# Attention scores on quarters of TensorE instead of its full array

**Trace summary.** The page is one execution under the profiler, slowest core; times in us unless marked ns, Lnnn a source line. Parts: engine busy times, 40 slices in busy tenths (PEclk is TensorE's granted clock), DMA queues, the critical chain, the costliest instruction groups (busy, mean ns, idle before and its releaser), DMA issues.

```text
span 1643.8 us, 22353 instructions
## 1 busy us (share of the span) xinstructions
PE 1634.6 (99%) x8154; PEld 1399.9 (85%) x8154; DVE 884.3 (54%) x1415; ACT 651.9 (40%) x1206; POOL 244.5 (15%) x373
## 2 busy tenths in 40 slices
PE   8999999999999999999999999999999999999999
PEld 7888888888888888888888898898898998988998
DVE  8666464464644646444344666456456456456443
ACT  4432222222222222222345656446445445445443
POOL 3603011020120120200125651000000000000000
PEclk9999999999999999999999999999999999999999
DMA  9423232132232223311314535544544544544541
GB/s 223 111 62 99 55 97 68 35 109 64 79 80 68 70 63 92 84 56 41 113 51 169 196 141 167 173 122 130 178 122 129 184 116 125 189 116 119 159 114 65
DMA packets 179981, 182.25 MB, mean 111 GB/s; under 512 B 87648, under 2 KB 112096, under 8 KB 179872
## 3 DMA queue, kind: packets, MB, share of 16 engines
q1 hardware_dynamic: 174352, 162.73, 35.0%
q0 software_dynamic: 5520, 18.09, 3.0%
HBM read 136.18 MB, written 44.56 MB: 110 GB/s over the span
## 4 chain that ended last, share of the span: by engine, by line
PE 98%; DVE 1%; ACT 0%; DMA 0%; POOL 0%; issue 0%; SPq 0%; ACTq 0%
PE h_banks L775 8%; PE h_banks L776 8%; PE h_banks L780 8%; PE y_banks L794 8%; PE y_banks L796 8%; PE y_banks L795 8%; PE h_banks L828 7%; PE h_banks L829 7%; PE h_banks L831 7%; PE y_banks L856 5%; PE y_banks L854 5%; PE y_banks L858 5%; PE a_banks L854 3%; PE a_banks L856 3%; PE a_banks L858 3%; PE a_banks L717 2%
## 5 line engine op out<-in xcount | busy, mean ns | idle before, releaser
L1244 ACT ACTIVATE act_buf<-h_banks 128x512 f32<-128x512 f32 x144 | 86.1, 598 | 416.8 <-PE h_banks L780 416.8
L1010 DVE TENSOR_TENSOR act_buf<-h_banks,act_buf 128x512 f32<-128x512 f32 x144 | 99.4, 691 | 273.2 <-ACT act_buf L1244 273.2
L775 PE MATMUL h_banks<-x_hi,wi_hi 128*128 128x512 f32 x576 | 229.9, 399 | 0.0
L828 PE MATMUL h_banks<-c_hi,w_ring 128*128 128x384 f32 x672 | 225.8, 336 | 0.0
L829 PE MATMUL h_banks<-c_hi,w_ring 128*128 128x384 f32 x672 | 225.2, 335 | 0.0
L794 PE MATMUL y_banks<-g_hi,wo_hi 128*128 128x512 f32 x576 | 225.1, 391 | 0.0
L776 PE MATMUL h_banks<-x_hi,wi_lo 128*128 128x512 f32 x576 | 224.9, 390 | 0.0
L796 PE MATMUL y_banks<-g_hi,wo_lo 128*128 128x512 f32 x576 | 224.2, 389 | 0.0
L795 PE MATMUL y_banks<-g_lo,wo_hi 128*128 128x512 f32 x576 | 224.2, 389 | 0.0
L831 PE MATMUL h_banks<-c_lo,w_ring 128*128 128x384 f32 x672 | 170.6, 334 | 0.0
L1094 DVE SCALAR_TENSOR_TENSOR r<-h,r 128x384 f32<-128x384 f32 x144 | 86.0, 597 | 128.4 <-ACT r L1311 128.4
(11 more groups left out here) (183 smaller groups left out, 2589.3 us busy)
## 6 DMA issues: line engine op xcount, KB each, us to landing
w_ring<-w_sums SPq DMA_DIRECT2D x280, 256.0 KB, 2.6
w_sums<-w_ring SPq DMA_DIRECT2D x56, 256.0 KB, 2.0
p_scratch<-ring SPq DMA_DIRECT2D x28, 384.0 KB, 2.4
x_raw<-x_scratch SPq DMA_DIRECT2D x6, 1536.0 KB, 8.1
x_scratch<-y_buf POOLq DMA_DIRECT2D x32, 256.0 KB, 2.7
ring<-in_q SPq DMA_DIRECT2D x496, 16.0 KB, 1.9
ring<-in_moe_w_out SPq DMA_DIRECT2D x29, 256.0 KB
y_buf<-p_scratch SPq DMA_DIRECT2D x56, 128.0 KB
```

Source lines behind the costliest of these rows:

```text
L775: e.matmul(bank, wi_hi[:, f, c, :], x_hi[:, n % 2, c, :], start=c == 0, stop=False)
L828: e.matmul(bank, w[:, 0, c, :], c_hi[:, r, c, :], start=opens and c == 0, stop=False, skip_group_check=True)
```

**Old kernel.**

| what | value |
|---|---|
| median of three runs | 1645.75 us |
| the profiled execution's time, its span | 1645.57 us, 1643.8 us |
| granted TensorE clock | 1.0 of full speed |
| PE, PEld busy | 99%, 85% of the span |
| DVE, ACT, POOL busy | 54%, 40%, 15% |
| scores' matmuls (L717), records in the page's numbering | x296 on a_banks, 20.6 to 772.9 us |
| distance between the starts of 512-column matmuls near 154 us | 0.23 us |

**Reference program.**

```python
# q, k, v: (8, 8, 576, 64); w_in: (512, 2048); w_out: (2048, 512), for each of two layers
k_p = k.reshape(B, H, Sp, pool, D).mean(axis=3)          # pool = 8, Sp = 72
v_p = v.reshape(B, H, Sp, pool, D).mean(axis=3)
scores = scale * np.matmul(q, k_p.transpose(0, 1, 3, 2))
scores = scores - np.max(scores, axis=-1, keepdims=True)
attn = np.exp(scores)
attn = attn / (np.sum(attn, axis=-1, keepdims=True) + 1e-09)
attn_out = np.matmul(attn, v_p)
x = attn_out.transpose(0, 2, 1, 3).reshape(B * S, H * D)  # 4608 x 512
h = x @ w_in1;  x = (h - np.tanh(h)) @ w_out1
h = x @ w_in2;  out = np.where(h >= 1, h, np.where(h <= -1, 0, (h + 1) ** 2 / 4)) @ w_out2
```

**Patch.** From tile 4 on a tile's scores are formed by 16 matmuls: one head (64 of the array's rows) by 64 tokens (64 of its columns), with 72 columns of keys and without the zeros of the block diagonal. Even heads go to bank 0 and odd heads to bank 1 of the pair, where before heads 0 to 3 went to bank 0 and heads 4 to 7 to bank 1. The division writes the heads back in their old order.

```diff
+        def squares_of(t):
+            return [(row, (t * P + row) // S) for row in range(0, P, D)]
+
+        def heads_of(t, x):
+            return x.rearrange("p (h i) s -> p i h s", i=2) if t >= TPB else x.rearrange("p (i h) s -> p i h s", i=2)
...
                 e.wait_ge(s_kT, 2 * (tile_halves(t)[-1][0] + 1))
+                if t >= TPB:
+                    for m in range(PAIRS):
+                        for row, b in squares_of(t):
+                            for par in range(2):
+                                rows = slice(par * D, (par + 1) * D)
+                                i = e.matmul(banks[row:row + D, par, m * SP:(m + 1) * SP],
+                                             qT[rows, 0, m * P + row:m * P + row + D], kT[rows, b % 2, m, par, :],
+                                             start=True, stop=True)
+                    i.then_inc(s_sc, 1)
+                    return
                 for m in range(PAIRS):
...
-                e.tensor_tensor(e3.rearrange("p (i h) s -> p i h s", i=2), both,
+                e.tensor_tensor(heads_of(t, e3), both,
                                 halves.unsqueeze(3).to_broadcast([P, 2, HH, SP]), ALU.mult).then_inc(s_prob, 1)
```

**Forecast.** TensorE was taken to bound the kernel: 1.27 us of its queue for 0.88, 0.39 us in each of 28 tiles, adds 11 us and gives 1657, lowered to 1655 us for some overlap of four; range 1640 to 1676.

**Effect.** The edit hardly moved the run time (-0.24%).

The changed kernel takes 1641.55 us (median of ten runs) against 1645.94 for the kernel before; the ratio is 0.9976 with a 95% interval of 0.9968 to 0.9984, so it is faster by 0.24%, some 4 us. A second set of runs of both, taken later, gave 1641.5 against 1645.53 us, ratio 0.9978 (0.9968 to 0.9988). TensorE still holds the chain.

A forecast was written before the change was run, and what follows sets the result against it.

The forecast's parts named there:

- the rival case: Scores' block: all four quarters run at once, 0.79 us a block, about 5 us saved, 1641 us; no chance of its own.
- the mechanism that the forecast was built on: Scores' block: two records at once, 0.96 us of streaming, plus 0.31 us for the array's shape: 1.27 for 0.88 us.
- TensorE bounds the kernel, and what the block takes from its queue is the result: Whole kernel: TensorE and its weight loads hold 98% of the chain; the vector work reading the banks has slack.
- The price of the array's shape: Scores' block among full-width neighbours: 0.31 us more a block, read from the attend block; split tiles paid already.
- Two quarters run at once, not four: Scores' block: 32 records of 0.06 us, two at once, stream for 0.96 us, no less than before.
- the order of starts: TensorE's queue in the scores' block: records start in order, a matmul's two share a quarter, so two run at once.
- The other side: Scores' block: four quarters at once, 0.48 + 0.31 us, saving 0.09 us in 28 tiles, 0.48 in four; no separate chance.

**Why the prediction was wrong.**

The kernel was forecast at 1655 us, slower than the 1646 of before, with 1640 to 1676 as the range. It takes 1641.5: inside the range, but faster by 0.24% where slower was forecast. The range held it only because it reached down to the rival case; the mechanism that the forecast was built on did not occur. A quarter is a part of TensorE's array of 64 rows by 64 columns, a half of the kernel before one of 128 rows by 64 columns. Step by step:

- **TensorE bounds the kernel, and what the block takes from its queue is the result.** Right. Savings of 0.113 us in each of 28 tiles and 0.41 in the four that a border between batches splits, one new wait of 1.0 us and a start that is 0.4 us shorter give 4.2 us, where the spans differ by 4.1.

- **The price of the array's shape is 0.31 us for a block.** Right within 0.03, but in part by luck. It was read from the block that applies the values, with 16 records at 0.104 us, up to the first full-width matmul behind it. The pairs of that block start 0.216 us apart (the first two 0.267), so eight pairs stream for 1.72 us and not 1.66; on the other hand the second matmul behind it starts 0.11 us late, which was left out. With both, the block pays 0.35 us. The old scores' block was left short by the same 0.11: it costs 0.99 us of the queue, not 0.88, so that even with two quarters at once the loss would have been some 9 us and not 11. The old matmuls cut to 64 tokens each in every tile, with nothing else changed, took 1654.82 us: from the matmul ahead of a block to the second one behind it 1.78 us instead of 1.44, so 0.34 us for the shape. The Trainium skill's page TensorEngine Tiling (Array Packing), section Key Properties, says that a change of the tiling mode drains TensorE; the trace agrees, with a first record 0.32 us behind the last full-width one, which streams for 0.23, on the way in.

- **Two quarters run at once, not four.** This is the step that failed. It was argued that the two records of an fp32 matmul share a quarter and stand next to each other, and that records start in order, so that the second holds back the next quarter's matmul: 0.96 us of streaming in a block, no less than before. From its first to its last record the block takes 0.51 us. In every 0.06 us four records start, one in each quarter. The second record of a matmul waits in its own quarter and lets the others pass. How many can wait there was measured by the order of the same 16 matmuls: with two of a quarter next to each other (four records) the kernel took 1642.97 us and four still started at a time; with four next to each other (eight records) it took 1670.51, and the second quarter came in only with the fifth record of the first, with three still to come. The old trace could not say whether four parts would run at once, but it held a sign against the order of starts, which is shown below.

- **The other side, four at once, 1641 us.** This is what happened, with 0.51 + 0.35 us for a block where it had 0.48 + 0.31. It had put the saving at 0.09 us in whole tiles and 0.48 in the four split ones; measured were 0.127 and 0.466 up to the second matmul behind the block. It was held for the less likely case because of the order of starts alone.

**The sign in the old trace.** In the tiles that such a border splits the matmuls alternate between two halves, with two records each. In strict order the second half's first record would start behind the first half's second. The windows at such a block in the kernel before (slice in us, its length, busy time of PE with the records of the block that run in it, the same for PEld, clock, DMA) have two records in the first slice and two more in the second:

```profile
250.46:250.62 0.16, 0.15 (x2) 0.16 (x4) 1.00 0.03 13
250.62:250.76 0.14, 0.14 (x4) 0.14 (x4) 1.00 0.07 29
```

The first two start 7 ns apart and the next 0.17 us behind the first. Two records of one half are 0.12 us apart, so a matmul of one half had passed the waiting second record of the other.

**The main cause of the outcome** is that four quarters of the array load and stream at once, which cuts a tile's streaming from 0.98 us (eight records at 0.122) to 0.51 and so outweighs the 0.34 us that the shape costs. The streaming can halve because the zeros are gone: 32 records of 72 columns on a quarter each occupy the array half as long as eight of 144 columns on the whole of it, if the quarters run at once. What shows it is the order alone: the same matmuls placed so that the quarters run mostly one after another took 1670.51 us in a single run, 29.0 more than the change and 0.90 us more in each tile. Neither part alone is faster than the old block: one head by 128 tokens took 1650.49 us, since its pairs of records start 0.112 us apart, which the loads of 128 columns account for (about 0.11 us by an estimate from their durations) and the 0.0625 us of the streams do not; the block diagonal by 64 tokens took 1654.82.

**Where the rest went.** The saving of 4.8 us loses 1.0 at 648 us to one late gather, the DMA that brings the probabilities for the block that applies the values. With the block that applies the values one slot later this wait is gone and the kernel takes 1640.77 us beside 1641.5. The gather is issued about as long ahead of the block as in the kernel before (3.2 us), and takes up to about 1 us longer to land; why stays open.

**What to carry to other kernels.**

Judge a block by the distance between the full-width matmuls around it, not by its busy time: a change of the array's shape costs 0.34 us here, both sides taken together, and is paid once however many small matmuls stand in between. When small matmuls are spread over parts of the array, change the part with each matmul, and count the weight loads along with the streams: halves that shorten the stream but not the load lost to the full width. A trace in which two parts run at once does not say whether a third and a fourth would, but the first two starts in it say whether a matmul of one part passes a waiting one of another.

**What the runs showed of the hardware.**

A quarter of the array takes records ahead of its turn: one runs and three wait, while later records for other quarters start. The Trainium skill's page TensorE: Matmul & The Clock Gate, section The mechanism, has matmuls start and end strictly in the order of the program. The traces here differ if their starts are read by the quarter: two starts 5 ns apart can't be of one quarter, whose records are 0.06 us apart, and at that moment (four matmuls of a quarter next to each other) three records of the first quarter, earlier in the program, had not started. The records don't name their quarter, so this is an inference from the distances, borne out by the total: the strict order would have made two matmuls next to each other cost 1.0 us of streaming, and they cost 0.57. The limit is each quarter's own: with two matmuls of a quarter next to each other the fourth quarter's first record starts 40 ns after the block's first, while nine records ahead of it in the program wait in the other three.

Loads run at once too. Eight weight loads are under way in the first 0.1 us of a block after the change, and four matmul records start 6 to 7 ns apart. The same skill's page TensorEngine Tiling (Array Packing), section Instruction Overhead, gives each matmul an overhead of about 60 cycles, so that one column costs as much as 60; at the granted clock of 2.4 GHz 60 cycles would be 0.025 us (an estimate from that figure). The 72-column streams here lie above that, 0.0625 us apart in one quarter, but across quarters records follow at 0.016 us on average, so such an overhead, if there is one, is a quarter's own and not the whole array's.
